# One cut of q and k per pair on POOL, and other places for the first dense weights and inputs

## The chip, the cores and the metric

The kernel runs on one core of a Trainium2 chip. The metric is the device time of one execution in microseconds (us), as the median of several runs. TensorE is called PE here, VectorE DVE, ScalarE ACT, GpSimd POOL and SyncE SP, as in the profile.

## The reference

Three layers follow each other on 4 samples of 576 tokens and a model width of 512. The drawn inputs scale `moe2_wq` and `moe2_wk` by 8.

```
# 1. attention, 8 heads of 64, causal, with a bias from a running sum
scores = q @ k.T / 8 + min(-(cum[:, None] - cum[None, :]), 0)     # cum = cumsum(max(s, 0))
attn   = softmax(where(causal, -1e9, scores));  x = attn @ v      # -> [4, 576, 512]
# 2. mixing along the tokens, then a dense layer along the width
h = x.T @ U @ V;  u = x + h.T                                     # U: 576 x 32, V: 32 x 576
x = u + relu(u @ w_ch1) @ w_ch2                                   # 512 -> 2048 -> 512
# 3. four attention experts of head width 64, of which each token takes its best two
logits = x @ w_gate;  w = softmax over the top 2
out = sum over e of w_e * (softmax(causal(x wq_e (x wk_e).T / 8)) @ x wv_e @ wo_e)
```

## The kernel before

Each engine has a program of its own, written out by hand, and the engines meet at semaphores. Nothing is scheduled by a compiler: what stands ahead in an engine's program runs ahead. Where a product needs more precision than one pass gives, a value is held as a high and a low part (`hi` is a copy, `lo` is the value less the copy), and a product is three matmuls, hi by hi, lo by hi and hi by lo.

**First stage** (attention, `phA`). The 32 heads are worked in 16 pairs. A loop body takes two pairs, u = 0 and u = 1, and is written out for its first and last turn: 8 bodies, 16 halves. In each half PE makes ten score tiles (`slot`), DVE adds the bias `ncum` and takes the row minimum (`dve_min`), ACT takes the exponential (`Pb`), PE transposes it into `ptp`, ACT and DVE split that into `PThi` and `PTlo`, and PE multiplies by v (`Vhl`) into `O`. At the second tile of a half DVE adds a constant to the pair's row sums (`row_sum`, 128x10, an instruction from SBUF to SBUF) and takes their reciprocal `inv` (`dve_invert`); PE transposes `inv` right behind (L1024), ahead of the tile's other transposes.

POOL's work in a half (`values_a`): it waits until PE has transposed all six parts of the current `cut` and until q and k of the next pair have landed (`qkn`), and cuts those into `cut` (`cut_pair`, `cut_qk`); then it splits v (`split_v` and a subtraction), and last it scales the pair two before into `xT` (`scale_rows`, L747). `cut_hi` and `cut_lo` count the copies and the subtractions, two of each for a pair, k first. PE waits for `cut_lo` ahead of k's and of q's transposes (`transpose_qk`, L1057 and L1062), which stand between the score tiles of the half that follows; SP waits for it before it loads the pair behind.

**Mixing** (behind the first stage). For each sample b = 0 to 3 and token tile t = 0 to 4, PE transposes a tile of sample b+1 (L1094), which ACT and DVE split into `xnhi` and `xnlo`; it multiplies sample b's tile by U into `ptp` (L924 to L926); and for b > 0 and t > 0 it makes a pair of half rows of sample b-1's result, `mixed(n)` (L1115), into `O`. DVE adds the even ones to `xT` (L1743), ACT copies the odd ones out (L1433) and POOL adds them (L778). PE may make `mixed(n)` only when `mixed(n-2)` has been taken from its bank. Behind a sample's last tile ACT and DVE turn the product into `tst` (L1456, L1786), which the first pair of the next sample needs. Into these steps the first two tiles of dense weights (`weights`: two ACT instructions, two DVE instructions) and the first chunk of dense inputs in two halves (`inputs`: one ACT, one DVE instruction each) are put, by two tables whose keys are (b, t):

```
if (b, t) in FIRST_WEIGHTS:
    if b == 1:
        act.wait_ge(phA.scaled, 2 * BODIES_A)
    weights(FIRST_WEIGHTS[b, t])
if (b, t) in FIRST_INPUTS:
    inputs(0, [U_PARTS[FIRST_INPUTS[b, t]]])
```

They run on ACT and DVE in that place: behind the step's token tile and mixed rows, and at t = 4 ahead of `tst`.

**Dense stage.** Five chunks of up to 512 tokens; for each of 16 tiles f of the hidden width, `hidden(c, f)` and `share(c, f-1)` are 12 matmuls each. In the first chunk each f also splits the weights f + 2; SP loads them two ahead (`load_ffn`), and waits for `wf_hi` and `wf_lo` of f - 2. The last four pairs of mixed rows stand between the first hidden products. The third layer follows, built like the first stage.

Of the kernel before, what the change touches and what calls it, by code (L numbers as in the profile page):

```python
# [23 lines left out]
ALU = mybir.AluOpType  # L24
# [9 lines left out]
def at(const, per_body, d):  # L34

    return d * per_body + const
# [46 lines left out]
def attention_moe_experts_kernel(  # L83
# [41 lines left out]
    def sb(name, shape, dt):  # L125
        size = {F32: 4, F32R: 4, BF16: 2}[dt]
        for n in shape[1:]:
            size *= n
        t = nc.alloc_sbuf_tensor_at(name, shape, dt, offset=place["at"])
        place["at"] += (size + 63) // 64 * 64  # L130
        assert place["at"] <= nc.sbuf_usable_end, (name, place["at"])
        return t
# [35 lines left out]
    qkn = [sb(f"qkn{i}", [P, 2, NT, 2, D], F32) for i in range(2)]  # L168
    cut = sb("cut", [P, 2, NT, 2, 2, D], F32R)
# [104 lines left out]
    with ExitStack() as ctx:  # L274
# [3 lines left out]
        def sem(name):  # L278
            return ctx.enter_context(nc.semaphore(name))
# [10 lines left out]
        cut_hi, cut_lo = sem("cut_hi"), sem("cut_lo")  # L290
# [60 lines left out]
        def natural(u):  # L351

            return [("N", u, what, h) for what, h in (("K", 0), ("K", 1), ("K", 2), ("Q", 0), ("Q", 1), ("Q", 2))]

        for u in range(2):
            a, b, n = score[2 * u], score[2 * u + 1], natural(1 - u)
# [9 lines left out]
        a, b, c, d_ = score  # L366
# [49 lines left out]

        MIXED = ((), (0, 1), (2, 3), (4, 5), (6, 7))

        FIRST_WEIGHTS = {(1, 2): 0, (1, 4): 1}

        FIRST_INPUTS = {(2, 2): 0, (2, 4): 1}

        NC = len(chunks)

# [15 lines left out]
        def hold(e):  # L440

            e.sem_inc(held, 1)
# [39 lines left out]
        def units(ph, part, x):  # L482

            return [c for y_, c in ph.plan[part] if y_[0:len(x)] == x]
# [194 lines left out]
            pool.tensor_copy(dst[0], src).then_inc(v_part, 1)  # L679
            return dst  # L680

        def cut_qk(pool, count, par, arrived, free):

            if free is not None:
                pool.wait_ge(phA.filled, free)
            pool.wait_ge(qk_in[par], arrived)
            hold(pool)

            for w in (1, 0):
                src = qkn[par][:, w].rearrange("p t h d -> p (t h) d")  # L690
                dst = cut[:, w].rearrange("p t h x d -> p (t h) x d")
                pool.tensor_copy(dst[:, :, 0, :], src).then_inc(cut_hi, 1)
                pool.wait_ge(cut_hi, count(w))
                hold(pool)
                pool.tensor_tensor(dst[:, :, 1, :], src, dst[:, :, 0, :], ALU.subtract).then_inc(cut_lo, 1)

        @block.gpsimd
        def _(pool):
# [24 lines left out]
            def values_a(d, kind):  # L723
                for u in range(2):
                    pair = at(u, 2, d)

                    if kind != "last" or u == 0:
                        cut_pair(kind, u, d)
                    pool.wait_ge(v_in[u], at(48, 48, d))
                    dst = split_v(pool, phA, u, pair, vn[u][:, :, :, :], kind == "first")  # L730
                    pool.wait_ge(v_part, at(u + 1, 2, d))
                    pool.tensor_tensor(dst[1], vn[u][:, :, :, :], dst[0], ALU.subtract).then_inc(phA.v_split, 1)
                    if exists(d, u - 2):
                        scale_rows(at(u - 2, 2, d), u)

            def cut_pair(kind, u, d):
                part, less = (kind, 0) if u else ("prologue", 0) if kind == "first" else ("middle", 1)
                c = units(phA, part, ("N", u, "Q", 2))[0]
                cut_qk(pool, lambda w: at(2 * u + 3 - w, 4, d), 1 - u, at(96, 96, d) if u == 0 else at(144, 96, d),
                       at(c.end - less * phA.per, phA.per, d))  # L740

            def scale_rows(pair, par):
# [32 lines left out]
            for m in range(SHARED):  # L775
                pool.wait_ge(h_out, m + 1)
                x = xTv[:, m, HALF:S]
# [578 lines left out]
        def exchanged_views(c, x, a):  # L1356

            part, b = x[3], D - a
            if part < 2:
                return KX[0][a:a + D, part, 0:4 * P], bank_of(c)[b:b + D, :]  # L1360
            return KX[0][a:a + D, :, 4 * P:S], bank_of(c)[b:b + D, 0:2 * TAIL].rearrange("p (h n) -> p h n", h=2)

        @block.scalar
        def _(act):
# [14 lines left out]
            for x, c in phA.plan["prologue"]:  # L1379
                if x[2] == "K" and x[3] < 2:  # L1380
# [4 lines left out]
                    dst, src = exchanged_views(c, x, 0)  # L1385
# [14 lines left out]
            def tokens(b, ts=range(NT)):  # L1400
                for t in ts:
                    n = b * NT + t
                    w = width[t]
                    act.wait_ge(xn_t, n + 1)
                    if t == 0 and b >= 2:

                        act.wait_ge(t_ps, b - 1)
                    act.activation(xnhi[b % 2][0:w, t, :], banks[n % 4][0:w, :], ACT.Copy).then_inc(xn_hi, 1)

            def weights(f):  # L1410
                act.wait_ge(w_ld[f % 2], 32 * (f // 2 + 1))
                act.activation(w1hi[:, f], w1raw[:, f % 2], ACT.Copy)
                act.activation(w2hi[:, f], w2raw[:, f % 2], ACT.Copy).then_inc(wf_hi, 1)

            def inputs(c, parts=U_PARTS):
                act.wait_ge(h_add, DT if c == 0 else SHARED + 2 * DT)
                act.wait_ge(h_pool, DT if c == 0 else SHARED)
                if c:

                    act.wait_ge(h_done, FT * c)  # L1420
                for js in parts:
                    for b, lo, hi, to in chunk_pieces(c):
                        last = act.activation(uhi[:, js, to:to + hi - lo],
                                              xTv[:, b * DT + js.start:b * DT + js.stop, lo:hi], ACT.Copy)
                    last.then_inc(u_hi, 1)

            def mixed_out(n):

                m = n // 2
                act.wait_ge(h_ps, n + 1)  # L1430
                if m >= 2:
                    act.wait_ge(h_pool, m - 1)
                act.activation(mixed_half[m % 2][:, :], O[:, 1, 0:HALF], ACT.Copy).then_inc(h_out, 1)  # L1433
# [3 lines left out]
            for b in range(B):  # L1437
                for t in range(NT):
                    if b + 1 < B:
                        tokens(b + 1, (t,))  # L1440
                    if b:
                        for n in MIXED[t]:
                            if n % 2:
                                mixed_out((b - 1) * 2 * DT + n)
                    if (b, t) in FIRST_WEIGHTS:
                        if b == 1:

                            act.wait_ge(phA.scaled, 2 * BODIES_A)
                        weights(FIRST_WEIGHTS[b, t])
                    if (b, t) in FIRST_INPUTS:  # L1450
                        inputs(0, [U_PARTS[FIRST_INPUTS[b, t]]])
                act.wait_ge(t_ps, b + 1)
                if b:

                    act.wait_ge(h_ps, b * 2 * DT)
                act.activation(tst[:, :], ptp[b % 2][0:3 * RANK, :], ACT.Copy).then_inc(t_hi, 1)  # L1456
# [191 lines left out]
        def _(dve):  # L1648
# [84 lines left out]
            def weights(f):  # L1733
                dve.wait_ge(wf_hi, f + 1)
                dve.tensor_tensor(w1lo[:, f], w1raw[:, f % 2], w1hi[:, f], ALU.subtract)
                dve.tensor_tensor(w2lo[:, f], w2raw[:, f % 2], w2hi[:, f], ALU.subtract).then_inc(wf_lo, 1)

            def add_mixed(n):
                if n % 2 and n < 2 * SHARED:
                    return  # L1740
                half = slice(n % 2 * HALF, (n % 2 + 1) * HALF)
                dve.wait_ge(h_ps, n + 1)
                dve.tensor_tensor(xTv[:, n // 2, half], O[:, n % 2, 0:HALF], xTv[:, n // 2, half], ALU.add)\  # L1743
                   .then_inc(h_add, 1)

            def inputs(c, part=None):
                for n, js in enumerate(U_PARTS):
                    if part not in (None, n):
                        continue
                    dve.wait_ge(u_hi, 2 * c + n + 1)  # L1750
                    for b, lo, hi, to in chunk_pieces(c):
                        last = dve.tensor_tensor(ulo[:, js, to:to + hi - lo],
                                                 xTv[:, b * DT + js.start:b * DT + js.stop, lo:hi],
                                                 uhi[:, js, to:to + hi - lo], ALU.subtract)
                    last.then_inc(u_lo, 1)
# [16 lines left out]
            for b in range(B):  # L1772
                for t in range(NT):
                    if b + 1 < B:
                        token_low(b + 1, t)
                    if b:
                        for n in MIXED[t]:
                            add_mixed((b - 1) * 2 * DT + n)
# [3 lines that stand above are left out]
                        inputs(0, FIRST_INPUTS[b, t])  # L1782
                dve.wait_ge(t_hi, b + 1)
# [145 lines left out]
```

## Time and profile before

| | |
|---|---|
| three runs | 943.79, 945.78, 945.93 us; median 945.78 |
| the profiled execution | 946.27 us, of which its span is 944.5 |
| busy share of the span | PE 93%, DVE 51%, ACT 48%, POOL 25% |
| first stage | 0 to about 279 us |
| mixing | to 316.8 us |
| dense stage | to about 755 us |

Times below are microseconds from the start of the span. An engine's row gives its start and duration; what stands in brackets behind it is how long the engine had been idle, and whose end let it go on. An instruction may start some 0.1 us before the end of the one ahead, since they overlap at their ends.

### The profile page before, as it was taken

Reading aid. Unit: us, or ns where it says so; the run is one execution under the profiler, and the core shown is the slowest. Engines: PE = TensorE matmul, PEld = TensorE weight load, DVE = VectorE, ACT = ScalarE, POOL = GpSimd, SP = SyncE. Lnnn points to the kernel's source line nnn. Section 1 sums busy time; section 2 is a strip of 40 time slices with the busy share of each in tenths; the row PEclk is TensorE's granted clock in tenths of the full one; section 3 lists DMA queues with packets and bytes.
Section 4 is the critical chain, followed back from the end, with each engine's and each line's share of the span. In section 5 each row is a group of like instructions: output and inputs, shape, how many; then the busy total and the mean of one; then the engine's idle time right before and its main releaser. Section 6 shows DMA issues by size and latency. Waiting matters only on the chain.

```text
span 944.5 us, 16980 instructions
## 1 busy us (share of the span) xinstructions
PE 882.3 (93%) x5229; PEld 745.4 (79%) x5229; DVE 480.2 (51%) x1245; ACT 449.8 (48%) x1154; POOL 236.8 (25%) x333
## 2 busy tenths in 40 slices
PE   7988998889888899999999999999999898999987
PEld 4777777777776788888888888888999787888876
DVE  6787887888877543231131113111334657475553
ACT  5777777777776422211111111111133667576664
POOL 3535536355443100000000000000003627071421
PEclk9999999999999999999999999999999999999989
DMA  8645555455411133400000000000001111212111
GB/s 199 159 127 154 143 135 151 123 154 138 113 42 55 45 111 102 100 1 1 1 0 1 1 1 1 0 1 1 1 1 26 26 39 39 83 43 71 48 55 67
DMA packets 94384, 60.42 MB, mean 64 GB/s; under 512 B 68214, under 2 KB 76636, under 8 KB 94332
## 3 DMA queue, kind: packets, MB, share of 16 engines
q1 hardware_dynamic: 93132, 59.44, 23.2%
q8 instruction: 31, 0.51, 0.2%
q10 hardware_dynamic: 1200, 0.30, 0.1%
q14 instruction: 21, 0.17, 0.1%
HBM read 41.24 MB, written 4.91 MB: 49 GB/s over the span
## 4 chain that ended last, share of the span: by engine, by line
PE 83%; issue 6%; DVE 4%; ACT 3%; SPq 2%; DMA 1%; DVEq 0%; ACTq 0%
PE slot L924 11%; PE slot L926 11%; PE slot L925 11%; PE ptp L968 8%; PE ptp L924 7%; PE ptp L926 7%; PE ptp L925 7%; PE O L998 6%; PE slot L948 5%; PE slot L949 4%; PE slot L1057 1%; PE ptp L982 1%; PE slot L952 1%; PE slot L1062 1%; SPq L509 1%
## 5 line engine op out<-in xcount | busy, mean ns | idle before, releaser
L1465 ACT ACTIVATE hhi<-ptp 128x512 fp32r<-128x512 f32 (+1 forms) x80 | 44.4, 555 | 318.9 <-PE ptp L926 318.9
L1792 DVE SCALAR_TENSOR_TENSOR hlo<-ptp,hhi 128x512 fp32r<-128x512 f32 (+1 forms) x80 | 51.0, 638 | 277.4 <-ACT hhi L1465 277.4
L1295 ACT ACTIVATE Pb<-biased,row_min 64x576 f32<-64x576 f32 (+4 forms) x240 | 144.9, 604 | 79.7 <-DVE row_min L1580 77.9
L968 PE MATMUL ptp<-identf,Pb 128*128 128x128 f32 (+1 forms) x720 | 113.5, 266 | 33.6 <-issue 31.7
L1591 DVE TENSOR_TENSOR PTlo<-ptp,PThi 128x320 fp32r<-128x320 f32 (+4 forms) x240 | 116.2, 485 | 21.2 <-ACT PThi L1308 16.1
L924 PE MATMUL slot<-hhi,w2hi 128*128 128x512 f32 (+1 forms) x320 | 117.8, 368 | 0.3 <-DVE hlo L1792 0.3
L926 PE MATMUL ptp<-uhi,w1lo 128*128 128x512 f32 (+1 forms) x320 | 117.7, 368 | 0.0
L924 PE MATMUL ptp<-uhi,w1hi 128*128 128x512 f32 (+1 forms) x320 | 117.7, 368 | 0.0
L926 PE MATMUL slot<-hhi,w2lo 128*128 128x512 f32 (+1 forms) x320 | 117.7, 368 | 0.0
L925 PE MATMUL ptp<-ulo,w1hi 128*128 128x512 f32 (+1 forms) x320 | 117.7, 368 | 0.0
L925 PE MATMUL slot<-hlo,w2hi 128*128 128x512 f32 (+1 forms) x320 | 117.7, 368 | 0.0
L968 PEld LDWEIGHTS ptp<-identf,Pb 128*128 128x128 f32 (+1 forms) x720 | 72.5, 141 | 54.0 <-issue 48.3
L1580 DVE CUSTOM_DVE_ANT_0 biased<-slot,ncum 64x576 f32<-64x576 f32 (+4 forms) x160 | 86.8, 542 | 37.9 <-PE slot L952 23.0
L1308 ACT ACTIVATE PThi<-ptp 128x320 fp32r<-128x320 f32 (+4 forms) x240 | 102.1, 425 | 4.2 <-PE ptp L975 2.4
L948 PE MATMUL slot<-QK 128*128 128x288 f32 (+4 forms) x288 | 98.7, 348 | 5.0 <-DVE QK L1644 2.2
L782 POOL MEMSET x2hi<- 128x256 f32 x1 | 0.3, 312 | 394.8 <-PE slot L926 394.8
L949 PE MATMUL slot<-KX,QK 128*128 128x288 f32 (+4 forms) x288 | 89.0, 314 | 0.0
L998 PE MATMUL O<-PThi,Vhl 128*128 128x512 f32 (+4 forms) x240 | 88.0, 377 | 0.0
L1580 DVE CUSTOM_DVE_ANT_0 biased<-slot,zmask 64x576 f32<-64x576 f32 (+4 forms) x80 | 43.2, 540 | 67.2 <-PE slot L949 59.3
L998 PE MATMUL O<-PTlo,Vhl 128*128 128x512 f32 (+4 forms) x240 | 73.5, 329 | 0.0
L924 PEld LDWEIGHTS slot<-hhi,w2hi 128*128 128x128 f32 x320 | 60.4, 189 | 10.3 <-DVE hlo L1792 0.5
L925 PEld LDWEIGHTS ptp<-ulo,w1hi 128*128 128x128 f32 x320 | 60.4, 189 | 10.1
(186 smaller groups left out, 1781.9 us busy)
## 6 DMA issues: line engine op xcount, KB each, us to landing
KX<-QK SPq DMA_DIRECT2D x46, 288.0 KB, 3.9
ncum<-neg_cum SPq DMA_DIRECT2D x32, 288.0 KB, 3.7
norm<-factors SPq DMA_DIRECT2D x46, 144.0 KB, 3.0
qkn<-in_q SPq DMA_DIRECT2D x32, 128.0 KB, 2.9
vn<-in_v SPq DMA_DIRECT2D x32, 128.0 KB, 2.9
w1raw<-in_moe_w_ch SPq DMA_DIRECT2D x16, 256.0 KB, 2.6
w2raw<-in_moe_w_ch SPq DMA_DIRECT2D x16, 256.0 KB, 3.0
out<-osb SPq DMA_DIRECT2D x16, 256.0 KB, 2.0
```

Source lines behind the costliest of these rows:

```text
L924: pe.matmul(out_ap, a[0], b[0], start=first, stop=False)
L925: pe.matmul(out_ap, a[0], b[1], start=False, stop=False)
L926: return pe.matmul(out_ap, a[1], b[0], start=False, stop=last)
L948: pe.matmul(dst, QK[u][:, h, qs], QK[u][:, 2 + h, ks], start=True, stop=False)
L949: last = pe.matmul(dst, QK[u][:, h, qs], KX[u][:, h, ks], start=False, stop=not masked)
L968: last = pe.transpose(ptp[n % 2][:, j * w:(j + 1) * w], Pb[i][0:w, j * P:(j + 1) * P], identf[0:w, 0:w])
L998: last = pe.matmul(out_, Vhl[u][:, j, h, :], p[h][:, j * KSTEP + lo:j * KSTEP + S], start=j == 0 and p is PThi, stop=j == NT - 1 and p is ...
L1295: act.activation(Pb[i][0:w, 0:n], biased[0:w, m % 2, 0:n], ACT.Exp, bias=row_min[0:w, m % 10:m % 10 + 1], scale=-1.0, accum_out=row_sum[u] ...
L1308: last = act.activation(pt_tile(PThi[h], i, w), ptp[n % 2][:, 0:(i + 1) * w].rearrange("p (j w) -> p j w", w=w), ACT.Copy)
L1580: dve.tensor_tensor_reduce(out=shape(biased[0:w, m % 2, 0:n]), in0=src, in1=shape(bias_of(w, i, n)), scale=1.0, scalar=BIG, op0=ALU.add, o ...
L1591: last = dve.tensor_tensor(pt_tile(PTlo[h], i, w), ptp[n % 2][:, 0:(i + 1) * w].rearrange("p (j w) -> p j w", w=w), pt_tile(PThi[h], i, w) ...
L1792: dve.scalar_tensor_tensor(out=hlo[f % 2][:, 0:n], in0=hidden_bank(c, f), scalar=0.0, in1=hhi[f % 2][:, 0:n], op0=ALU.max, op1=ALU.subtrac ...
```

## The change

POOL's cut of a pair becomes one copy and one subtraction over q and k together, each of 128x1280 elements and counted as two on its semaphore. Only the first pair that POOL cuts keeps the order k, then q, in four instructions. In mixing, the first weight tile moves from (1, 2) to (0, 4) and the second from (1, 4) to (3, 3); the halves of the inputs move from (2, 2) and (2, 4) to (2, 3) and (3, 0). The wait for POOL's last scaling goes with the first weight tile.

```
-        FIRST_WEIGHTS = {(1, 2): 0, (1, 4): 1}
-        FIRST_INPUTS = {(2, 2): 0, (2, 4): 1}
+        FIRST_WEIGHTS = {(0, 4): 0, (3, 3): 1}
+        FIRST_INPUTS = {(2, 3): 0, (3, 0): 1}
...
-            for w in (1, 0):
-                src = qkn[par][:, w].rearrange("p t h d -> p (t h) d")
-                dst = cut[:, w].rearrange("p t h x d -> p (t h) x d")
-                pool.tensor_copy(dst[:, :, 0, :], src).then_inc(cut_hi, 1)
-                pool.wait_ge(cut_hi, count(w))
+            for ws, end in (((1, 2), 0), ((0, 1), 1)) if k_first else (((0, 2), 1),):
+                src = qkn[par][:, ws[0]:ws[1]].rearrange("p w t h d -> p (w t h) d")
+                dst = cut[:, ws[0]:ws[1]].rearrange("p w t h x d -> p (w t h) x d")
+                more = 1 if k_first else 2
+                pool.tensor_copy(dst[:, :, 0, :], src).then_inc(cut_hi, more)
+                pool.wait_ge(cut_hi, count(end))
                 hold(pool)
-                pool.tensor_tensor(dst[:, :, 1, :], src, dst[:, :, 0, :], ALU.subtract).then_inc(cut_lo, 1)
+                pool.tensor_tensor(dst[:, :, 1, :], src, dst[:, :, 0, :], ALU.subtract).then_inc(cut_lo, more)
...
                     if (b, t) in FIRST_WEIGHTS:
-                        if b == 1:
+                        if b == 0:
```

POOL's program in the loop body, the cut for one pair. Before, with its v split behind it:

```order
L692 CAST cut<-qkn_78 128x10x64
L693 ISA
L695 TENSOR_TENSOR cut<-qkn_78,cut 128x10x64
L692 CAST cut<-qkn_78 128x10x64
L693 REGISTER_ALU
L695 TENSOR_TENSOR cut<-qkn_78,cut 128x10x64
```

Of the change, where every line number is one higher:

```order
L693 CAST cut<-qkn_78 128x20x64
L694 ISA
L696 TENSOR_TENSOR cut<-qkn_78,cut 128x20x64
L730 ISA
L674 ISA
L679 CAST Vhl_59<-vn_80 128x5x2x64
```

Four instructions have become two of twice the length. ACT's program in mixing, from the last token tile of sample 1 (`xn_103`, 64x512) on; the rows of 128x288 copy mixed rows out. Before:

```order
L1408 ACTIVATE xn_103<-slot 64x512
L1456 ACTIVATE tst<-ptp 96x512
L1408 ACTIVATE xn_101<-slot 128x512 x2
L1433 ACTIVATE mixed_half_111<-O 128x288
L1408 ACTIVATE xn_101<-slot 128x512
L1433 ACTIVATE mixed_half_112<-O 128x288
L1412 ACTIVATE w1hi<-w1raw 128x512
L1413 ACTIVATE w2hi<-w2raw 128x512
L1408 ACTIVATE xn_101<-slot 128x512
```

Of the change:

```order
L1409 ACTIVATE xn_103<-slot 64x512
L1413 ACTIVATE w1hi<-w1raw 128x512
L1414 ACTIVATE w2hi<-w2raw 128x512
L1457 ACTIVATE tst<-ptp 96x512
L1409 ACTIVATE xn_101<-slot 128x512 x2
L1434 ACTIVATE mixed_half_111<-O 128x288
L1409 ACTIVATE xn_101<-slot 128x512
L1434 ACTIVATE mixed_half_112<-O 128x288
L1409 ACTIVATE xn_101<-slot 128x512
```

The first weight tile now stands ahead of sample 0's `tst`, and nothing stands between the mixed rows of sample 0. DVE's program from the third tile of sample 3 on (its adds are the rows of 128x288). Before:

```order
L1730 TENSOR_TENSOR xn_104<-slot,xn_103 128x512
L1743 TENSOR_TENSOR xT<-O,xT 128x288
L1752 TENSOR_TENSOR ulo<-xT,uhi 128x1024
L1730 TENSOR_TENSOR xn_104<-slot,xn_103 128x512
L1743 TENSOR_TENSOR xT<-O,xT 128x288
L1730 TENSOR_TENSOR xn_104<-slot,xn_103 64x512
L1743 TENSOR_TENSOR xT<-O,xT 128x288
L1752 TENSOR_TENSOR ulo<-xT,uhi 128x1024
L1786 TENSOR_TENSOR tst<-ptp,tst 32x512
L1743 TENSOR_TENSOR xT<-O,xT 128x288 x4
L1786 TENSOR_TENSOR tst<-ptp,tst 32x512
```

Of the change:

```order
L1731 TENSOR_TENSOR xn_104<-slot,xn_103 128x512
L1744 TENSOR_TENSOR xT<-O,xT 128x288
L1753 TENSOR_TENSOR ulo<-xT,uhi 128x1024
L1731 TENSOR_TENSOR xn_104<-slot,xn_103 64x512
L1744 TENSOR_TENSOR xT<-O,xT 128x288
L1787 TENSOR_TENSOR tst<-ptp,tst 32x512
L1753 TENSOR_TENSOR ulo<-xT,uhi 128x1024
L1744 TENSOR_TENSOR xT<-O,xT 128x288 x3
L1736 TENSOR_TENSOR w1lo<-w1raw,w1hi 128x512
L1737 TENSOR_TENSOR w2lo<-w2raw,w2hi 128x512
L1744 TENSOR_TENSOR xT<-O,xT 128x288
L1787 TENSOR_TENSOR tst<-ptp,tst 32x512
```

The first input half stands one step later, the second has changed places with sample 2's `tst`, and the second weight tile stands in the last sample, one add and a `tst` ahead of the dense stage.

## Rows read from the trace of the kernel before

**Rows 1.** Busy time by stretch: PE, PEld, DVE, ACT, POOL, PE's granted clock, DMA share, GB/s

```profile
31.65:249.92 218.27, 195.86 (x1419) 161.81 (x1418) 177.77 (x521) 170.21 (x484) 105.02 (x91) 1.00 0.54 140
311.61:316.81 5.20, 5.20 (x17) 3.92 (x18) 1.37 (x3) 1.23 (x3) 2.27 (x3) 0.67 0.00 0
316.80:755.00 438.20, 434.00 (x2199) 370.79 (x2198) 122.26 (x235) 97.33 (x200) 23.99 (x60) 1.00 0.08 23
```

**Rows 2.** Timeline of POOL: one half, the next cut's start, the last scaling

```profile
39.84 0.72 POOL L692 CAST cut<-qkn 128x640 fp32r<-128x640 f32 x1 [9.16 <-PE slot L1062]
...
43.12 1.57 POOL L695 TENSOR_TENSOR cut<-qkn,cut 128x640 fp32r<-128x640 f32 x1 [0.18 <-POOL cut L692]
...
46.95 1.41 POOL L747 TENSOR_TENSOR xT<-summed,norm 128x576 f32 x1
56.63 0.72 POOL L692 CAST cut<-qkn 128x640 fp32r<-128x640 f32 x1 [8.27 <-PE slot L1062]
...
285.68 1.43 POOL L747 TENSOR_TENSOR xT<-summed,norm 128x576 f32<-128x576 f32 x1 [9.11 <-DVE summed L1609]
```

**Rows 3.** Timeline of DVE: row sums and reciprocals of several halves

```profile
31.46 0.16 DVE L1621 TENSOR_SCALAR row_sum<-row_sum 128x10 f32<-128x10 f32 x1
...
47.78 0.61 DVE L1621 TENSOR_SCALAR row_sum<-row_sum 128x10 f32<-128x10 f32 x1
48.43 0.22 DVE L1624 RECIPROCAL inv<-row_sum 128x10 f32<-128x10 f32 x1
...
64.56 0.62 DVE L1621 TENSOR_SCALAR row_sum<-row_sum 128x10 f32<-128x10 f32 x1
...
82.04 0.22 DVE L1624 RECIPROCAL inv<-row_sum 128x10 f32<-128x10 f32 x1
...
98.16 0.65 DVE L1621 TENSOR_SCALAR row_sum<-row_sum 128x10 f32<-128x10 f32 x1
```

**Rows 4.** Busy time of L1621 alone, 32 to 250 us

```profile
32.00:250.00 218.00, 6.44 (x13) 1.00 0.54 140
```

**Rows 5.** Timeline of PE: first reading of the new cut; the reciprocal's transpose

```profile
45.14 0.60 PE L1057 MATMUL slot<-identf,cut 128*128 128x128 f32 x4
...
48.70 0.33 PE L1024 MATMUL ptp<-identf,inv 128*128 128x128 f32 x1 [0.63 <-DVE inv L1624]
```

**Rows 6.** Timeline of PE in mixing: pairs of mixed rows, first dense matmul

```profile
291.98 0.43 PE L1115 MATMUL O<-Vst,tst 96*128 96x288 f32 x2
...
293.38 0.43 PE L1115 MATMUL O<-Vst,tst 96*128 96x288 f32 x2
...
297.65 0.54 PE L1115 MATMUL O<-Vst,tst 96*128 96x288 f32 x2 [1.08 <-DVE xT L1743]
...
301.76 0.53 PE L1115 MATMUL O<-Vst,tst 96*128 96x288 f32 x2 [1.32 <-DVE tst L1786]
...
307.65 0.53 PE L1115 MATMUL O<-Vst,tst 96*128 96x288 f32 x2 [0.95 <-DVE xT L1743]
...
311.61 0.53 PE L1115 MATMUL O<-Vst,tst 96*128 96x288 f32 x2 [2.04 <-DVE tst L1786]
...
316.81 0.40 PE L924 MATMUL ptp<-uhi,w1hi 128*128 128x512 f32 x1
```

**Rows 7.** Chain that ended last, in mixing: start, length, what

```profile
295.33 0.69 DVE w1lo L1735
...
305.41 1.23 DVE ulo L1752
```

**Rows 8.** POOL by line and form: count, busy us, mean ns

```profile
L695 POOL TENSOR_TENSOR cut<-qkn,cut 128x640 fp32r<-128x640 f32 x30 | 46.6, 1553 | 5.4 <-POOL cut L692 5.4
...
L747 POOL TENSOR_TENSOR xT<-summed,norm 128x576 f32 x12 | 16.9, 1412 | 0.0
...
L906 POOL CAST x2hi<-xT 128x576 fp32r x8 | 5.0, 668 | 1.3 <-PE slot L926 1.3
```

**Rows 9.** Timeline of DVE: `tst` of sample 0

```profile
290.40 0.68 DVE L1786 TENSOR_TENSOR tst<-ptp,tst 32x512 fp32r<-32x512 f32 x1 [0.21 <-ACT tst L1456]
```

More of the change, by code:

```diff
@@ L680, in split_v, with cut_qk @@
             return dst
-        def cut_qk(pool, count, par, arrived, free):
+        def cut_qk(pool, count, k_first, par, arrived, free):
             if free is not None:
@@ L738, in cut_pair @@
                 c = units(phA, part, ("N", u, "Q", 2))[0]
-                cut_qk(pool, lambda w: at(2 * u + 3 - w, 4, d), 1 - u, at(96, 96, d) if u == 0 else at(144, 96, d),
+                cut_qk(pool, lambda end: at(2 * u + 2 + end, 4, d), kind == "first" and u == 0, 1 - u, at(96, 96, d) if u == 0 else at(144, 96, d),
                        at(c.end - less * phA.per, phA.per, d))
```

## The prediction

> **What bounds the kernel now.** First the busy time of the engines by stretch: from 316.8 to 755 us PE is busy for 434.00 of 438.2 us (the dense stage: nothing to win there but an earlier start); from 31.65 to 249.92 us (13 halves of the first stage's body, 16.79 us each) for 195.86 of 218.27 us [rows 1]. The third stretch that matters is mixing, 290 to 316.8 us, where PE stands idle in front of single matmuls. So the change touches two stretches in which PE waits. What ends those waits decides, and the timelines show it.
>
> In the first stage POOL looks idle: in each half it starts cutting q and k (39.84), ends the fourth instruction at 43.12 + 1.57 = 44.69, splits v, and ends with the scaling of the pair two before, 46.95 + 1.41 = 48.36 [rows 2]. But DVE meets it there. The tiny addition to `row_sum` (128x10) takes 0.16 us at 31.46, where POOL has no scaling, and 0.61 us at 47.78: it ends at 48.39, 0.03 us behind POOL's scaling [rows 3]. In the 13 halves from 32 to 250 us it is so each time that they overlap, and the 13 additions take 6.44 us; at 0.16 us each they would take 2.08, so 4.36 us are stalls [rows 4]. I read them one by one: eight of 0.45 to 0.53 us, four of 0.10 to 0.16, one of none. They are on the path: the reciprocal behind it starts at 48.43, PE stands idle for 0.63 us until it has it and goes on at 48.70 [rows 3, 5], and from there the chain of waits runs on PE with one short gap to the last transposes of the cut, behind which POOL starts its next cut at 56.63 [rows 2], 8.20 us after the reciprocal. POOL's chain of 8.52 us and these 8.20 us, with 0.07 us between, are the 16.79 us of a half. POOL is in the loop, though it is busy for under half of the time.
>
> The Trainium skill says the same of the mechanism: by its page "SBUF — State Buffer", section "SBUF: two separate sides", a GpSimd instruction and a VectorE instruction in a two-port mode exclude each other for a whole instruction. By this rule the addition ends with POOL's instruction, as the trace has it (0.03 us behind); it also speaks against the change, since a POOL instruction of twice the length may hold DVE for longer, so a `row_sum` addition that fell into the subtraction would wait for all of it. By the rows it doesn't fall there: it comes at 47.78, 3.1 us behind the end of the cut.
>
> In mixing, PE's idle times stand in front of pairs of mixed matmuls: 1.08, 1.32, 0.95 and 2.04 us, 5.39 together [rows 6]. In the chain of waits what comes ahead of each is the splitting of dense weights or inputs on ACT and DVE [rows 7].
>
> **The change, part 1: POOL's cut.** 14 of 15 cuts become one copy and one subtraction of 1280 elements; the first keeps four instructions. Now a cut lasts from 39.84 to 44.69, 4.85 us [rows 2]. For 1280 elements the trace has no row. From copies of 576 and 640 (668 and 720 ns) the slope is 0.81 ns an element, so 1.24 us; from multiplications and subtractions of 576 and 640 (1412 and 1553 ns) it is 2.2 ns, so 2.96 us [rows 8]; with the 0.18 us between them 4.38 us, a saving of 0.47. The other bound is twice the price, 1.44 + 0.18 + 3.10 = 4.72 us, a saving of 0.13. I take 0.47, since the rows at 576 and 640 both show the slope.
>
> A stall shrinks by what it has, up to the saving: at 0.47 us, 4.25 of the 4.36 us; at 0.13 us, 1.5 us. That the loop follows, and isn't held by ACT, I take from the distances of one reciprocal to the next addition: from 48.43 to 64.56 (with a stall of 0.45 us ahead) and from 82.04 to 98.16 (with none) they are 16.13 and 16.12 us [rows 3], so what follows counts from the reciprocal. Term: -4.2 us.
>
> What it costs: k is now ready with q, 4.38 us behind the cut's start instead of 2.44. PE first reads it at 45.14 [rows 5], 5.30 us behind the start, the tightest of the 14. Cover of 0.9 us (0.6 by the upper price), so nothing. Without it, PE would wait 14 times. v's split and SP's next loads of q and k come earlier by the saving; nobody waits for them.
>
> **Part 2: mixing.** Step by step from 290 us, with the durations of before: DVE takes 0.69 us for a half of a weight tile (0.60 start to start) and 1.23 for an input half [rows 7], ACT some 0.1 less each. A step of PE (a tile's transposes, a product, a pair) takes 1.40 us where nothing waits (291.98 to 293.38) [rows 6].
> - Weights 0 stand ahead of sample 0's `tst`. ACT needs POOL's last scaling, which ended at 285.68 + 1.43 = 287.11 [rows 2]; ACT gets there at 289.4, so no wait. ACT is done at 290.5, DVE's low parts at 291.8, its `tst` at 292.5 (before 290.40 + 0.68 = 291.08) [rows 9]. PE's first pair starts at 292.6 instead of 291.98 [rows 6]: 0.6 later, and 0.2 more at the next pair, as DVE has two token tiles to catch up on.
> - The pair that waited 1.08 us comes at 297.4 instead of 297.65: its add no longer stands behind weights.
> - The `tst` of sample 1 has no weights ahead of it: from 297.4 the pair and its copy out (0.9), `tst` on ACT (0.6) and on DVE (0.7), so 299.5 or 299.6. PE is there only at 299.9 (two tiles, two products): no wait, 299.9 instead of 301.76.
> - Three steps of 1.4 and 1.6 us without a wait bring the last pair of sample 2's step to 304.35 instead of 307.65.
> - Input half 0 now stands one step later, at (2, 3): ACT ends it at 304.6, DVE at 305.8; behind it the last token tile (0.6), an add (0.4) and `tst` (0.7): 307.5. PE waits from 306.0: 1.5 us. 307.5 instead of 311.61.
> - Input half 1 stands at (3, 0), behind `tst`: DVE has it at 308.6, so the next add is at 309.0 and PE waits 0.45 us. Weights 1 at (3, 3) stand ahead of one add (0.46) and `tst`, both needed only behind the first hidden product (2.75 us): covered.
> - From that pair to the first dense matmul it was 5.20 us before, 311.61 to 316.81 [rows 6], at a granted clock of 0.67 [rows 1]; at full clock 3.5 us. With the 0.45 and some 0.4 for small waits the dense stage starts at 311.85 instead of 316.81. Some 1.5 us of that is that the clock stays up.
> SP's load of weight tile 3 waits for weights 1, now at 313.3; PE needs that tile's product only 10 us later: covered.
> Term: -4.95 us. Behind it PE is the bound until 755 us, so all of it arrives.
>
> **Sum.** The profiled execution took 946.27 us; less 4.2 and 4.95 is 937.1. The median of the three runs shown, 945.78, is 0.5 us lower, which gives 936.6. I say 937.0.
>
> **Rivals.**
> - The clock falls all the same. It fell behind the idle time of 2.04 us, not behind that of 1.32 us [rows 1, 6]; mine is 1.5. The Trainium skill's "TensorE: Matmul & The Clock Gate", section "What's actually happening", says that the default is the throttled state and activity releases it. The piece costs 1.5 us again: 938.5. Chance 0.15.
> - The merged pair saves 0.13 to 0.3 us: 938 to 939.8. For it: no row over 640 elements. Chance 0.12.
> - The first stage doesn't follow POOL, because ACT, which is busy right through the stall, holds the loop: 0 instead of 4.2, 941.2. Against it: the equal distances above and the chain of waits. Chance 0.12.
> - Mixing gains only half, as other pairs wait where I have none: 939.5. Chance 0.08.
> - Slower: POOL's rate falls for the long instructions. POOL's chain is in the loop 13 times, so what the pair takes over 4.85 us counts 13 times. It decides from 4.85 + 4.95/13 = 5.23 us, where mixing's gain is used up (946). At 5.5 us k also comes 0.2 us late in 14 halves: +8.5 + 2.8 - 4.95, 952. Against it: 576 to 640 elements show no such step. Chance 0.03.
> - The rest, 0.50, is the forecast, with its own range of 935.5 to 938.3.
>
> The range of 935.5 to 941.5 takes in the bounds of the copy's price, the clock and the stage that doesn't follow. Over 0.3% is 2.8 us, about what a measurement here can tell: faster needs under 943.0. All cases but the last rival and a double miss give it: faster 0.92, same 0.04, slower 0.04.
>
> **What the profile after would show.** The pair on POOL at 1.24 and 2.96 us; the 13 `row_sum` additions together near 2.2 us instead of 6.44; the reciprocals of 13 halves over some 214 us instead of 218.27; no idle PE ahead of the transposes of k. In mixing, the idle times ahead of the pairs near 0.6, 0.2, 1.5 and 0.4; the granted clock 1.00 up to the dense stage, which begins some 9.1 us earlier. I am wrong if additions are short and the halves stay at 16.79 us, if the clock falls, or if the dense stage loses on a late weight tile.

## The result

Over 12 runs the changed kernel takes 939.08 us in the median (935.19 to 942.28), the kernel before, over 12 runs too, 945.86 (941.94 to 948.46). The ratio is 0.9922, with a 95% interval of 0.9905 to 0.9939: 7.4 us less, between 5.8 and 9.0. The forecast was 937.0, within 935.5 to 941.5, and faster.

The profiled execution shows more than that, a span of 933.6 instead of 944.5 us. So the first view to read is the busy time by stretch, with the stretches cut at the same instructions in both kernels. Of the changed kernel: the 13 halves from the first reciprocal of the first stage on; the last reciprocal to the first dense matmul; to the last dense matmul; the rest. The columns are those of [rows 1].

```profile
31.50:246.61 215.11, 196.35 (x1420) 161.76 (x1418) 174.81 (x521) 169.28 (x482) 101.21 (x65) 1.00 0.56 142
275.14:308.86 33.72, 31.43 (x184) 24.61 (x183) 25.53 (x44) 22.66 (x44) 10.33 (x12) 1.00 0.08 25
308.86:705.77 396.91, 396.13 (x1930) 335.38 (x1928) 100.22 (x172) 72.88 (x135) 1.14 (x2) 1.00 0.08 23
705.77:933.60 227.83, 205.38 (x1382) 182.84 (x1381) 132.77 (x383) 144.00 (x383) 93.17 (x179) 0.98 0.18 52
```

The last three stretches of the kernel before:

```profile
278.44:316.81 38.37, 32.87 (x184) 25.92 (x183) 26.63 (x46) 22.51 (x44) 10.72 (x12) 0.96 0.11 36
316.81:713.00 396.19, 395.89 (x1930) 335.46 (x1928) 98.41 (x170) 72.67 (x134) 0.94 (x2) 1.00 0.07 22
713.00:944.50 231.50, 208.72 (x1382) 185.23 (x1381) 132.69 (x383) 143.88 (x383) 92.97 (x179) 0.97 0.17 51
```

The 13 halves went from 218.27 [rows 1] to 215.11 us, 3.16 less; mixing from 38.37 to 33.72, 4.65 less; the dense stage from 396.19 to 396.91, 0.72 more. That is 7.1 us, which fits the ratio. Another 3.7 us of the spans are in the last stretch, which runs the same program in both: the clock had fallen for more of it before (0.97 against 0.98). A second profile of the changed kernel shows that this differs from one execution to the next (below).

POOL's long pair, by line and form (count, busy us, mean ns), which answers to [rows 8]:

```profile
L696 POOL TENSOR_TENSOR cut<-qkn,cut 128x1280 fp32r<-128x1280 f32 x14 | 41.1, 2934 | 3.3 <-POOL cut L693 3.3
L693 POOL CAST cut<-qkn 128x1280 fp32r<-128x1280 f32 x14 | 17.5, 1252 | 114.6 <-PE slot L1063 111.0 <-DMA qkn<-in_k 3.6
```

1.25 and 2.93 us, where 1.24 and 2.96 were forecast. The 13 additions to `row_sum` together (busy time of that line alone, as in [rows 4]):

```profile
32.00:250.00 218.00, 2.94 (x13) 1.00 0.55 140
```

6.44 us have become 2.94, against 2.2 forecast. How one half looks now, in POOL's timeline:

```profile
89.79 1.25 POOL L693 CAST cut<-qkn 128x1280 fp32r<-128x1280 f32 x1 [8.81 <-PE slot L1063]
91.31 2.94 POOL L696 TENSOR_TENSOR cut<-qkn,cut 128x1280 fp32r<-128x1280 f32 x1 [0.27 <-POOL cut L693]
94.18 0.73 POOL L679 CAST Vhl<-vn 128x640 fp32r<-128x640 f32 x1
94.99 1.55 POOL L733 TENSOR_TENSOR Vhl<-vn,Vhl 128x640 fp32r<-128x640 f32 x1
96.51 1.41 POOL L748 TENSOR_TENSOR xT<-summed,norm 128x576 f32 x1
```

and in DVE's, with the addition of this half and of the next:

```profile
97.70 0.25 DVE L1622 TENSOR_SCALAR row_sum<-row_sum 128x10 f32<-128x10 f32 x1
97.99 0.22 DVE L1625 RECIPROCAL inv<-row_sum 128x10 f32<-128x10 f32 x1
...
114.45 0.16 DVE L1622 TENSOR_SCALAR row_sum<-row_sum 128x10 f32<-128x10 f32 x1
```

POOL's chain runs from 89.79 to 97.92, 8.13 us instead of 8.52 [rows 2], and the addition still ends 0.03 us behind it; in the next half POOL is done at 114.26, ahead of the addition. The subtraction starts 0.27 us behind the copy, not 0.18: in this half and every second one from here to the twelfth the cut saves 0.39 instead of 0.47.

Mixing, in PE's timeline, as in [rows 6]: the pairs that still wait, the first dense matmul, and the dense stage's first pair.

```profile
289.30 0.53 PE L1116 MATMUL O<-Vst,tst 96*128 96x288 f32 x2 [0.46 <-DVE tst L1787]
...
304.42 0.53 PE L1116 MATMUL O<-Vst,tst 96*128 96x288 f32 x2 [1.22 <-DVE tst L1787]
...
306.17 0.54 PE L1116 MATMUL O<-Vst,tst 96*128 96x288 f32 x2 [0.51 <-DVE xT L1744]
...
308.86 0.39 PE L925 MATMUL ptp<-uhi,w1hi 128*128 128x512 f32 x1
...
312.24 0.53 PE L1116 MATMUL O<-Vst,tst 96*128 96x288 f32 x2 [0.49 <-DVE tst L1787]
```

Idle times of 5.39 us have become 2.19, and a new one of 0.49 stands inside the dense stage.

### The profile page after: what moved, and what is told of

Read it like the earlier page. It is cut to its first block, busy times and chain, and to the rows that moved or that the text cites. A ratio compares the mean times of both kernels' runs of the same rounds, so it can differ in the third digit from the quotient of the medians.

```text
span 933.6 us, 16925 instructions
## 1 busy us (share of the span) xinstructions
PE 878.3 (94%) x5229; PEld 741.7 (79%) x5229; DVE 477.8 (51%) x1245; ACT 449.7 (48%) x1154; POOL 232.7 (25%) x305
## 4 chain that ended last, share of the span: by engine, by line
PE 86%; issue 7%; DVE 4%; ACT 3%; DVEq 0%; ACTq 0%
PE slot L925 11%; PE slot L926 11%; PE slot L927 11%; PE ptp L969 9%; PE ptp L925 7%; PE ptp L926 7%; PE ptp L927 7%; PE O L999 6%; PE slot L949 5%; PE slot L950 4%; PE slot L1058 2%; PE ptp L983 1%; PE slot L953 1%; PE slot L1095 1%; PE slot L1063 1%
## 5 line engine op out<-in xcount | busy, mean ns | idle before, releaser
L927 PEld LDWEIGHTS slot<-hhi,w2lo 128*128 128x128 f32 x320 | 60.3, 188 | 10.1
```

The lines of the kernel that those rows point to most:

```text
L927: return pe.matmul(out_ap, a[1], b[0], start=False, stop=last)
```

## The experiments

Two theories were at stake: that POOL's chain is in the first stage's loop by way of a DVE instruction that waits for it (rival: the meeting costs nothing), and that each wait of PE in mixing belongs to the splitting that stands ahead of it (rival: moving it only moves the wait). Since runs of one program differ by several us, I read each verdict from the stretches of the profile first and from the ratio second. The ratios rest on 6 to 12 runs of each kernel against 12 to 24 of the kernel before. All times are us; the "halves" are the 13 from the first to the fourteenth reciprocal, "mixing" is from the last reciprocal of the first stage to the first dense matmul.

| kernel | halves | mixing | dense | ratio to before (95%) |
|---|---|---|---|---|
| before | 218.27 | 38.37 | 396.19 | 1 |
| changed | 215.11 | 33.72 | 396.91 | 0.9922 (0.9905 to 0.9939) |
| POOL's cut alone | 214.84 | 38.36 | 396.18 | 0.9964 (0.9944 to 0.9983) |
| tables alone | 218.30 | 33.70 | 396.91 | 0.9977 (0.9955 to 0.9999) |
| before, no addition | 213.82 | 38.76 | 397.35 | 0.9958 (0.9938 to 0.9977) |
| changed, no addition | 213.78 | 33.73 | 396.90 | 0.9916 (0.9891 to 0.9941) |
| weights alone | 218.41 | 36.53 | 397.54 | 0.9960 (0.9939 to 0.9981) |
| inputs alone | 218.27 | 37.37 | 397.65 | 0.9995 (0.9973 to 1.0017) |
| longer POOL | 228.86 | 36.81 | 396.18 | 1.0085 (1.006 to 1.011) |
| weight tile 1 at (2, 0) | 213.69 | 35.13 | 396.18 | 0.9933 (0.9910 to 0.9956) |
| changed, no last add | 214.93 | 33.71 | 396.32 | one run |
| before, again | 218.40 | 38.32 | 396.18 | one run |
| changed, again | 214.81 | 33.73 | 396.90 | one run |

**The two parts apart.** POOL's cut alone is the kernel before with the new `cut_qk`; the other has the two tables and the moved wait.

> The kernel before with POOL's merged cut alone, the tables of mixing as before. Theory (POOL's chain is in the loop of the first stage): the 13 row_sum additions take 2.5 to 2.9 us together instead of 6.44, the reciprocals of halves 0 to 13 span 215.1 us instead of 218.3, and the kernel is 3.1 us faster (ratio 0.9967). Rival (the stage does not follow POOL, the gain in the profile of the change is something else's): additions short, but the reciprocals still 16.79 us apart and the time within 0.5 us of before. In mixing the idle times ahead of the pairs are the old ones, 1.08, 1.32, 0.95 and 2.04 us.

> The kernel before with the tables of mixing of the change alone, POOL's cut in four instructions. Theory: reciprocals stay 16.79 us apart; from the first pair of mixed rows to the first dense matmul it takes 4.6 to 5 us less than before, in which 1.5 us are the clock that stays up; ratio 0.9950, -4.7 us. Rival (the moved tiles only move the wait): the stage from sample 0's tst to the first dense matmul is shorter by no more than 2 us, and the clock falls as before.

The halves with POOL's cut alone, and mixing with the tables alone (columns as in [rows 1]):

```profile
33.40:248.24 214.84, 195.90 (x1419) 161.72 (x1418) 174.70 (x521) 168.85 (x482) 101.15 (x65) 1.00 0.56 142
```

```profile
280.44:314.14 33.70, 31.43 (x184) 24.59 (x183) 25.54 (x44) 22.65 (x44) 10.31 (x12) 1.00 0.08 25
```

Each part brings its stretch and leaves the other's length as it was: 3.43 us in the halves, 4.67 in mixing less 0.72 in the dense stage. Both rivals fall. The ratios agree with these stretches within their intervals (0.9964 is 3.4 us, 0.9977 is 2.2 us with 0.1 to 4.3), and their product is 0.994; but the ratio of 0.9950 expected for the tables lies outside, as it left out the 0.72 us.

One of the old idle times of mixing is missing with POOL's cut alone. They are 1.11, 0.95 and 2.04 us; behind the 1.11 the clock fell, and the 1.32 didn't come:

```profile
295.96:299.96 4.00, 4.00 (x15) 3.48 (x16) 2.82 (x5) 2.91 (x6) 0.80 (x1) 0.57 0.45 135
```

PE was slower there by about what it would have waited for next, so that mixing takes 38.36 us with two falls of the clock and 38.37 in the kernel before with one.

**Without the addition.** DVE's addition of 1e-9 is left out of the first stage:

```
-            dve.tensor_single_scalar(sums[:, :], sums[:, :], EPS, ALU.add).then_inc(ph.inv_step, 1)
-            dve.wait_ge(ph.inv_step, at(steps * pair + 1, 2 * steps, d))
+            if gate is not None:
+                dve.tensor_single_scalar(sums[:, :], sums[:, :], EPS, ALU.add).then_inc(ph.inv_step, 1)
+                dve.wait_ge(ph.inv_step, at(steps * pair + 1, 2 * steps, d))
```

> The kernel before without the addition of 1e-9 to the row sums in the first stage (left out, the reciprocal reads the sums themselves), so DVE has no instruction from SBUF to SBUF of that kind there. Theory (this addition is what waits for POOL, and the reciprocal isn't of the kind that does): the 13 stalls go, the halves come down from 16.79 to some 16.3 and 16.65 us by turns less 0.16 us each, so -4.4 to -6 us, more than the merged cut gives. Rival 1 (any DVE instruction from SBUF to SBUF waits for POOL): the reciprocal takes the stall over, -0.5 us at most beyond nothing. Rival 2 (POOL isn't in the loop): no change.

> The changed kernel without the addition of 1e-9 to the row sums in the first stage (left out). Theory: with the stalls gone POOL is out of the loop, so it comes out as the kernel before without the addition less the 4.7 us of mixing: some 1.3 to 2.5 us faster than the changed kernel, ratio to before 0.988 to 0.990. Rival (the stalls that are left in the changed kernel cost nothing): the same as the changed kernel.

The halves, first of the kernel before without the addition, then of the changed kernel without it:

```profile
33.20:247.02 213.82, 197.93 (x1420) 161.35 (x1418) 171.70 (x508) 168.97 (x482) 104.31 (x91) 1.00 0.56 143
```

```profile
31.58:245.36 213.78, 197.96 (x1420) 161.40 (x1418) 171.68 (x508) 168.96 (x482) 100.93 (x65) 1.00 0.55 143
```

POOL's scaling and DVE's reciprocal in one half of the first of these, POOL's timeline, then DVE's:

```profile
98.12 1.42 POOL L747 TENSOR_TENSOR xT<-summed,norm 128x576 f32 x1
```

```profile
98.73 0.29 DVE L1591 TENSOR_TENSOR PTlo<-ptp,PThi 128x128 fp32r<-128x128 f32 x1 [0.22 <-ACT PThi L1308]
98.94 0.21 DVE L1625 RECIPROCAL inv<-row_sum 128x10 f32<-128x10 f32 x1
```

The reciprocal takes 0.21 us in the middle of a POOL instruction that runs until 99.54, and 0.21 in each of the other halves, so not every DVE instruction from SBUF to SBUF waits for POOL: rival 1 falls. The halves take 213.82 us with POOL's old chain and 213.78 with the short one: with the meeting gone, the length of POOL's chain makes no difference. That is the sharpest evidence that the merged cut worked only through this one addition. The changed kernel without it is 1.3 us faster in the halves; the ratio (0.9916 against 0.9922) can't tell that from none. In the kernel before without the addition the clock stayed down longer ahead of the dense stage, and at 0.50 for its first 2 us: that, and not the addition, is in its 38.76 and 397.35 us. A softmax sum is at least 1, so the 1e-9 changes no value there in single precision.

**A longer chain.**

```
+            if ph is phA:
+                pool.memset(filler[:, :], 0.0)
             pool.tensor_copy(dst[0], src).then_inc(v_part, 1)
```

> The kernel before with one more POOL instruction in each half of the first stage, a memset of a scratch tile of 128x640 (0.63 us) ahead of the copy of v; it computes nothing that is used. Theory (POOL's chain is in the loop): each of the 13 halves takes 17.4 us instead of 16.79, the row_sum additions grow by less than that, as the loop turns slower as a whole; +8 us, ratio 1.0085. Rival (POOL only meets DVE by chance and the stage is bound by PE, DVE and ACT): the additions take up to 0.6 us more each, and the halves grow by much less than 0.6 us.

POOL's timeline with the added instruction (start, length), then the busy time by stretch, of the 13 halves, of the second and the fifth of them, and of the last part of mixing:

```profile
64.27 0.63 POOL L681 MEMSET filler<- 128x640 f32 x1
64.85 0.72 POOL L682 CAST Vhl<-vn 128x640 fp32r<-128x640 f32 x1
```

```profile
32.55:261.41 228.86, 202.32 (x1419) 167.06 (x1417) 183.15 (x520) 171.12 (x485) 112.49 (x104) 0.97 0.53 133
49.93:67.34 17.41, 16.45 (x109) 13.75 (x109) 13.33 (x40) 12.11 (x35) 7.43 (x8) 0.90 0.54 133
102.06:121.03 18.97, 16.81 (x109) 13.69 (x109) 14.10 (x40) 12.78 (x38) 8.65 (x8) 0.91 0.47 118
323.10:326.76 3.66, 3.66 (x17) 2.70 (x18) 1.37 (x3) 1.24 (x3) 2.27 (x3) 1.00 0.00 0
```

POOL's scaling and DVE's addition in the fourth half, where they meet, and in the second, where they don't:

```profile
100.60 1.40 POOL L750 TENSOR_TENSOR xT<-summed,norm 128x576 f32 x1
```

```profile
100.82 1.21 DVE L1624 TENSOR_SCALAR row_sum<-row_sum 128x10 f32<-128x10 f32 x1
```

```profile
67.17 1.41 POOL L750 TENSOR_TENSOR xT<-summed,norm 128x576 f32 x1
```

```profile
67.15 0.16 DVE L1624 TENSOR_SCALAR row_sum<-row_sum 128x10 f32<-128x10 f32 x1
```

Start to start the memset takes 0.58 us. Nine of the halves ran at a clock of 1.00 and take 17.32 to 17.40 us instead of 16.79, so some 0.58 more, one for one; the addition takes 0.69 to 1.26 us there and ends 0.02 to 0.03 us behind the scaling. In the other four the clock fell (0.90 or 0.91). Two of them take 18.97 and 18.80 us. The other two take 17.41 and 17.40, but not by POOL's chain: PE lost about 1 us by the clock, the addition came just ahead of the scaling and took 0.16. They look like the nine by chance. The ratio 1.0085 is 8.0 us. The last row by stretch is an unplanned control: from the last waiting pair to the first dense matmul this kernel takes 3.66 us at a clock of 1.00, the kernel before 5.20 at 0.67 [rows 1], for the same instructions behind a wait of the same length (2.06 us). So the fall costs 1.54 us there, and it doesn't follow from the wait alone.

**Weights or inputs alone.** The kernel before with one of the two tables changed.

> The kernel before with the two weight tiles moved to (0, 4) and (3, 3), the inputs where they were, POOL's cut in four instructions. Theory (each wait of PE in mixing belongs to the splitting that stands ahead of it): the waits of 1.08 and 1.32 us go, those of 0.95 and 2.04 us stay; the clock falls behind the last one as before; from the last reciprocal of the first stage to the first dense matmul 36 us instead of 38.37, and 0.7 us are lost again ahead of the dense stage's first pair; ratio 0.998. Rival (the waits follow one another, so only all four moves together help): 38 us or more, and new idle times of 1 us.

> The kernel before with the two input halves moved to (2, 3) and (3, 0), the weight tiles where they were, POOL's cut in four instructions. Theory: the waits of 1.08 and 1.32 us stay, 0.95 goes, 2.04 becomes 1.2 and 0.5 is new, the clock does not fall: from the last reciprocal to the first dense matmul 35.5 us instead of 38.37, and the dense stage keeps its 396.2 us; ratio 0.997. Rival (the clock fell because of the whole sparse stretch, not because of the 2.04 us): the clock falls all the same, 37 us.

With the weights alone the waits of 1.08 and 1.32 us are gone and those of 0.94 and 2.05 stay; with the inputs alone it is the other way round (1.10, 1.31, then 1.19 and 0.50). So each wait does belong to what stands ahead of it. The sizes were off where the clock came in. With the inputs alone mixing takes 37.37 us, not 35.5, since the clock fell at the pair of 0.50 us, the next behind the one of 1.19, where I had expected it to stay; and in both kernels the fall reached into the dense stage (397.54 and 397.65, at a clock of 0.50 in its first 2 us). The rival of the second expectation holds: a fall isn't tied to the wait of 2.04 us. With the weights alone the wait expected ahead of the dense stage's first pair didn't come, though weight tile 1 stands at (3, 3): PE has no more idle time in that stage than before, so the 1.35 us there are the clock. The ratio for the inputs, 0.9995, misses the 0.997 expected. That for the weights, 0.9960, is 3.8 us (1.8 to 5.8), where mixing and the dense stage of the one profile give 0.5; why was not looked into. So the ratios of the partial tables (0.9977, 0.9960, 0.9995) can't rank them.

**Weight tile 1 earlier.** The changed kernel without the addition, and `FIRST_WEIGHTS = {(0, 4): 0, (2, 0): 1}`.

> The changed kernel without the addition of 1e-9 in the first stage (left out; a softmax sum is at least 1, so in single precision it changes no value) and with weight tile 1 at (2, 0) instead of (3, 3). Theory: the dense stage gets back its 396.2 us (396.9 in the changed kernel, where its first pair waits for the last tst behind weight tile 1); in sample 2's steps DVE has 1.2 us more to do, most of which PE has in hand there, so the stretch ahead of the dense stage grows by 0.2 to 0.8 us: about as fast as without the move, or 0.5 us faster. Rival (DVE's backlog reaches the last pair of sample 2): 1.2 us longer, 0.5 us slower.

The dense stage is back at 396.18 us, but PE waits 1.13 us at 297.84 for DVE's add in sample 2's first pairs, and mixing takes 1.40 us more than the 33.73 without this move. The rival holds in its size: DVE's backlog reaches PE, only sooner than I had it. Against 0.9916 the ratio of 0.9933 can't tell; the stretches do.

**Where the 0.72 us of the dense stage come from.** The changed kernel, in which POOL counts its semaphore for the last copied-out row but leaves the addition out, so that one half row of the result lacks its mixed part:

```
+                if m == SHARED - 1:
+                    pool.sem_inc(h_pool, 1)
+                    continue
```

> The changed kernel without POOL's twelfth and last addition of a copied-out mixed row in mixing (left out; the semaphore is counted all the same). In the changed kernel DVE's second low part of weight tile 1 (w2lo) takes 1.30 us instead of 0.69: it ends behind POOL's addition, which itself ends late behind DVE's first low part. Theory (POOL and DVE exclude each other there too, and that is what makes the dense stage's first pair wait for 0.49 us): w2lo takes 0.69 us, the pair does not wait, and the stretch from the first dense matmul to the last of the dense stage takes 396.2 to 396.3 us instead of 396.91. Rival (weight tile 1 stands too late whatever POOL does): w2lo 0.69 us, but the pair still waits and the stretch stays at 396.7 us or more.

DVE's timeline of the changed kernel, ahead of the dense stage's first pair:

```profile
309.19 0.69 DVE L1736 TENSOR_TENSOR w1lo<-w1raw,w1hi 128x512 fp32r<-128x512 f32 x1 [1.15 <-ACT w2hi L1414]
309.80 1.30 DVE L1737 TENSOR_TENSOR w2lo<-w2raw,w2hi 128x512 fp32r<-128x512 f32 x1
```

POOL's timeline of the same kernel:

```profile
309.55 1.00 POOL L779 TENSOR_TENSOR xT<-xT,mixed_half 128x288 f32<-128x288 f32 x1 [0.55 <-ACT mixed_half L1434]
```

DVE's timeline without POOL's addition:

```profile
308.92 0.69 DVE L1739 TENSOR_TENSOR w1lo<-w1raw,w1hi 128x512 fp32r<-128x512 f32 x1 [1.15 <-ACT w2hi L1417]
309.53 0.69 DVE L1740 TENSOR_TENSOR w2lo<-w2raw,w2hi 128x512 fp32r<-128x512 f32 x1
```

POOL's addition, 0.79 to 0.81 us in ten of the twelve, takes 1.00, as it starts while DVE has its first low part in hand (until 309.88); DVE's second low part then ends behind POOL's (310.55), and takes 1.30. Without POOL's addition it takes 0.69, the dense stage's first pair has no idle time ahead of it, and the dense stage takes 396.32 us. The kernel with the weights alone agrees: there POOL's last addition starts at 316.83, behind DVE's second low part, which takes 0.68 us. The Trainium skill's page "SBUF — State Buffer", section "SBUF: two separate sides", names this case too, a VectorE instruction with two inputs in SBUF against a GpSimd instruction that reads SBUF; 1.30 against 0.69 us agrees.

**The two kernels again**, for their profiles.

> The kernel before once more, for its profile alone. If the clock falls ahead of the dense stage behind every idle time of 2.04 us, the stretch from the last pair with such a wait to the first dense matmul takes 5.2 us at a clock of 0.67 again; if the fall is a matter of chance, it is 3.66 us in some profiles. The first stage's 13 halves take 218.3 us in both.

> The changed kernel once more, for its profile alone. The first stage's 13 halves 215.1 us, from the last reciprocal to the first dense matmul 33.7 us with no fall of the clock, the dense stage 396.9 us. What differs from the first profile of it is the stretch behind the dense stage: 227.8 us there; I expect up to 5 us more by the clock alone.

Mixing, with the clock fallen, is 38.32 us in the one and 33.73 in the other, as before. The last stretch of the changed kernel, by stretch:

```profile
707.07:940.00 232.93, 210.17 (x1381) 186.42 (x1381) 132.69 (x383) 143.88 (x383) 92.91 (x179) 0.96 0.17 50
```

232.93 us at a clock of 0.96, against 227.83 at 0.98 in the first profile of the very same program. So the last stretch differs by 5.1 us with the clock from one execution to the next, more than the 3.7 us by which the two first profiles differ there; those need no effect of the change.

## Why the prediction was right

- **POOL is in the loop by way of the addition to `row_sum`.** Shown from three sides: a shorter chain (-3.4 us), a longer one (+0.58 us a half), and no addition (-4.45 us, with either chain). One of the 13 halves, the third, has no stall and keeps its 16.8 us in all of these but the longer one.
- **Price of the merged pair.** Right: 4.38 us forecast, 1.25 + 2.93 and a gap of 0.18 to 0.27 measured, 0.55 in one half.
- **The stage's term, -4.2 us, was too large**: 3.16 to 3.46 in the profiles with it. In the halves that had a stall of some 0.48, the pair saves 0.39 and not 0.47, for the subtraction starts 0.27 us behind the longer copy (five halves). The second of the 13 saves only 0.08, since its subtraction starts 0.55 us behind the copy (58.03). The first saves 0.27 in this profile, 0.26 in one other and 0.41 to 0.43 in two. These make up nearly all of what is missing. Why the subtraction starts later in those halves was not tried.
- **k later.** Right that it costs nothing, with less in hand than the 0.9 us forecast: the closest of the 14 cuts ends 0.65 us ahead of PE's first reading (60.98 and 61.63), and it is the one with the gap of 0.55.
- **Mixing's term, -4.95 us**: 4.65 in the profile, and idle times of 0.46, none, 1.22 and 0.51 us where some 0.6, 0.2, 1.5 and 0.45 stood. The same piece of the prediction has the step that failed: weight tile 1 at (3, 3) was called covered by the first hidden product. By the figures there the last `tst` ends at 313.3 + 0.46 + 0.7 = 314.46, 0.14 us ahead of PE's need at 311.85 + 2.75 = 314.60, a thin cover. I had not put POOL's addition next to DVE's splitting, though I had just used the same exclusion in the first stage. It costs 0.72 us in the dense stage, of which the experiment without POOL's last addition gives back 0.59. A dense stage that loses on a late weight tile was one of the signs of being wrong that the prediction names.
- **The clock.** Of mixing's 4.65 us 1.54 are the fall that isn't there any more (1.5 forecast). The reason given for it was too simple: behind a wait of 2.03 to 2.06 us it fell in five profiles and not in a sixth; it fell once behind 1.11 us, and once at the pair behind 1.19. With both tables changed it fell in mixing in none of five profiles, nor in the one with tile 1 at (2, 0), where PE waits 1.13 and 1.20. What decides it stays open. For an execution of the old kernel in which it stays up, the change brings 1.5 us less.
- **The sum.** What mixing gains arrives at the end but for the 0.72 us: 3.16 + 4.65 - 0.72 = 7.1 us, against a ratio that says 7.4 and a forecast of 9.15. So the two mechanisms hold, and each term was too large. 939.08 lies within the stated range of 935.5 to 941.5, which was made wide by the rivals, and above 935.5 to 938.3, the forecast's own. The pair's price came out as forecast and the clock stayed up, so no rival is what moved it.

## What to carry to other kernels

An engine that is busy for a quarter of the time can still set the pace, if one short instruction of another engine is shut out while it runs: look for an instruction of a fixed size whose duration varies (here 0.16 to 0.69 us), and compare its end with the ends on POOL. Take the meeting away (another form of instruction, another moment) before making the long instruction faster. And where work is moved into a gap of DVE, lay POOL's instructions beside it too, not only DVE's own queue.

## What the hardware showed that I had not expected

- An addition over 10 elements a partition, from SBUF to SBUF, waits for a POOL instruction for up to 0.5 us, and for 1.1 with the longer chain, while a reciprocal of the same tile takes its 0.21 us in the middle of one.
- POOL's cost from 640 to 1280 elements goes on along the line through 576 and 640: copy 0.72 to 1.25 us, subtraction 1.55 to 2.93, so less than double.
- A fall of the clock can cost nothing: with POOL's cut alone it fell twice in mixing, and one of the falls took the place of a wait of 1.3 us.
- The same program's last stretch took 227.83 and 232.93 us in two executions, at a granted clock of 0.98 and 0.96. With stretches cut at the same instructions, effects of 0.6 us can be read that the medians can't tell.
